# Logits as columns of the first outputs, one routing pass, stores by groups: a mixture-of-experts tail on one core

**Profiler page.** One profiled execution on the slowest core, in us unless ns is written; L12 is line 12 of the kernel. 1 busy time (PEld: TensorE's weight loads), 2 busy tenths in 40 slices (PEclk: granted clock), 3 DMA queues, 4 the chain that ended last, 5 costly groups with the idle time before them and its releaser, 6 DMA issues.

```text
span 212.2 us, 6686 instructions
## 1 busy us (share of the span) xinstructions
PE 197.4 (93%) x2592; PEld 145.6 (69%) x2593; DVE 152.5 (72%) x379; ACT 62.6 (30%) x145; POOL 86.5 (41%) x163
## 2 busy tenths in 40 slices
PE   6899989999999999999999999998999979999970
PEld 6887778888888888888877764434455744458770
DVE  2869998888879887988797643785470561769890
ACT  0311322232222222322322452142030482653510
POOL 2088878445544454564330300468430001121330
PEclk9999999999999999999999999999999999999998
DMA  4999999998886979599959999999400393002696
GB/s 131 264 253 240 290 276 300 254 283 250 232 284 196 305 195 293 155 307 283 299 177 397 424 353 426 432 429 425 185 3 0 119 335 142 2 0 74 243 365 218
DMA packets 22146, 52.18 MB, mean 246 GB/s; under 512 B 4832, under 2 KB 13536, under 8 KB 21088
## 3 DMA queue, kind: packets, MB, share of 16 engines
q1 hardware_dynamic: 18656, 46.48, 66.1%
q10 hardware_dynamic: 3456, 5.25, 9.2%
HBM read 46.99 MB, written 4.72 MB: 244 GB/s over the span
## 4 chain that ended last, share of the span: by engine, by line
PE 80%; DVE 6%; SPq 3%; issue 3%; DMA 3%; ACT 2%; DVEq 0%; ACTq 0%
PE ps L1452 11%; PE ps L1394 11%; PE ps L1475 6%; PE ps L1414 6%; PE ps L1603 5%; PE ps L1622 5%; PE ps L1483 5%; PE ps L1464 4%; PE ps L1428 4%; DMA raw<-rT 3%; PE ps L1493 2%; PE ps L1684 2%; SPq L478 2%; PE ps L1540 2%; PE ps L1794 2%
## 5 line engine op out<-in xcount | busy, mean ns | idle before, releaser
L640 POOL TENSOR_TENSOR kt<-raw,dec_k 128x512 f32<-128x512 f32 x23 | 36.8, 1600 | 38.5 <-PE ps L1394 24.6
L839 DVE TENSOR_TENSOR at<-ps,mask 128x1024 f32<-128x1024 f32 x24 | 29.2, 1218 | 1.0 <-PE ps L1394 1.0
L1157 ACT ACTIVATE xt<-ps 128x384 f32<-128x384 f32 x24 | 11.7, 491 | 61.3 <-PE ps L1483 43.3
L1394 PE MATMUL ps<-rt,kt 48*128 48x128 f32 x384 | 27.9, 284 | 1.4 <-DVE kt L858 0.7
L1394 PEld LDWEIGHTS ps<-rt,kt 48*128 48x128 f32 x384 | 23.4, 187 | 5.6 <-issue 3.3
L632 POOL TENSOR_TENSOR ks<-kn,dec_n 128x384 f32<-128x384 f32 x20 | 22.8, 1140 | 10.4 <-PE ps L1464 10.0
L1452 PE MATMUL ps<-at,vn 128*64 128x128 f32 x384 | 26.3, 279 | 0.0
L1452 PEld LDWEIGHTS ps<-at,vn 128*64 128x64 f32 x384 | 20.5, 136 | 4.7 <-issue 4.5
L1150 ACT ACTIVATE yt<-ps 128x512 f32<-128x512 f32 x24 | 14.4, 598 | 15.8 <-PE ps L1452 15.8
L820 DVE TENSOR_TENSOR rt<-raw,dec_r 128x512 f32<-128x512 f32 x24 | 17.2, 717 | 2.3 <-DMA raw<-rT 2.2
L842 DVE TENSOR_TENSOR rk<-raw 128x512 f32<-128x512 f32 x24 | 17.5, 730 | 0.3 <-PE ps L1428 0.3
(11 more groups left out here) (264 smaller groups left out, 337.7 us busy)
## 6 DMA issues: line engine op xcount, KB each, us to landing
w_first<-w1a SPq DMA_DIRECT2D x8, 768.0 KB, 6.7
w_first<-w2a SPq DMA_DIRECT2D x8, 768.0 KB, 6.6
a_slot<-w1a SPq DMA_DIRECT2D x4, 1536.0 KB, 15.1
x_slot<-w2a SPq DMA_DIRECT2D x3, 1536.0 KB, 14.2
out<-x SPq DMA_DIRECT2D x24, 192.0 KB, 2.3
kn<-k_nat SPq DMA_DIRECT2D x20, 192.0 KB, 5.5
vn<-v_nat SPq DMA_DIRECT2D x20, 192.0 KB, 6.0
raw<-kT ACTq DMA_DIRECT2D x20, 96.0 KB, 3.4
```

Source lines behind the costliest of these rows:

```text
L640: pool.tensor_tensor(kt[b % 2][:], k_raw[b], dec_k[:], ALU.mult).then_inc(kt_ready, 1)
L839: dve.tensor_tensor(at[i][:], scores.rearrange("p (h c) -> p h c", c=C), bcast(mask[:], 1, H), ALU.mult).then_inc(at_ready, 1)
L1394: last = pe.matmul(scores[:, (h * PAIRS + q) * C:(h * PAIRS + q + 1) * C], kt[i][rows, q, :], rt[i][rows, q, :], start=True, stop=True, sk ...
```

**Timings so far.**

- time, median of 3: 215.18 us
- the profiled execution's own time: 213.94 us
- its span: 212.2 us
- PE, DVE, ACT, POOL busy: 93%, 72%, 30%, 41%
- from 167 to 188 us (logits, first outputs, products with slots): PE, DVE busy: 19.08 of 21.00 us, 11.23 us
- from 188 to 206.4 us (second layer): PE, DVE busy: 16.47 of 18.40 us, 16.01 us
- from 206.4 us to the end: PE busy, DMA: 0.00 us, 228 GB/s
- granted clock in the three stretches: 1.00, 1.00, 0.86
- DMA, whole span: 52.18 MB, 246 GB/s mean

**Computes.**

```python
def _moe_ref(x, phi, w1, w2):                 # D=384, E=8, 4 slots per expert: 32 slots, F=1024
    logits = x @ phi
    ...                                        # d: softmax over tokens, slot_out: [32, D] by the experts
    c = np.exp(logits - logits.max(1, keepdims=True))
    c /= c.sum(1, keepdims=True) + 1e-09
    return c @ slot_out                        # the "first outputs", called x2 in the kernel

def _moe2_ref(x, w_skip, w_gate, w1, w2):     # x is the layer's input, 3072 x 384
    do_compute = x @ w_skip > 0
    xc = x[do_compute]
    logits = xc @ w_gate
    e_idx = np.argmax(logits, axis=1)
    gate_w = ...                               # softmax of the logits at e_idx
    for e in range(E):
        h = np.maximum(xc[e_idx == e] @ w1[e], 0.0)
        y[e_idx == e] = gate_w * (h @ w2[e])
    out = x.copy(); out[do_compute] = xc + y
    return out
```

**Change tried.** The ten logit columns stand ahead of the 384 channels in `so4`, and one matmul of 394 columns makes both for a tile. Group g of four tiles writes at column 10g of its banks, so that the logits of earlier groups stay in PSUM to the left of the outputs. When all 24 are copied, VectorE copies the logits out and routes all tiles in one pass; it also sums and inverts the exponentials, as GpSimd did part of before. The product with the slots' outputs (`product_g`) takes four of the first outputs between its three parts; `linear_rows` moves ahead of `hidden(0, 0)`, the count behind `hidden(1, 0)`, and `hidden(2, 0)` behind the first group's `second`. Nine of 24 first outputs are copied by VectorE instead of four. A tile holds every fourth of 512 tokens, by a strided write of `c4`, so that a partition's four tiles are four rows in a row of the output; 9 stores take 1 to 4 tiles each. Some banks are exchanged. The diff, without declarations:

```diff
@@ -51,10 +51,9 @@
     GW = SLOTS + 1
     SIDES = P // PICKS
     AHEAD_RAW = NRAW - 1
-    U_COUNT = 12
-    RL_REP, KEEP = 12, 8
-    U_EARLY, RL_EARLY, RL_EVERY = 5, 10, 3
-    RT = TILES // 2
+    STORED = (2, 4, 8, 12, 16, 20, 22, 23, 24)
+    STORES = len(STORED)
+    SO_REP, KEEP = 12, 8
     assert C == P and B == GE == REP == P // SLOTS and HALVES == 2 and FT == 2 * REP and SIDES == 2
 
     spot = [(nc.sbuf_base + 31) // 32 * 32]
...
@@ -346,11 +346,11 @@
         scores = ps[:, 0:2, :].rearrange("p a n -> p (a n)")
         y_banks = ps[:, YT:YT + 2, 0:PAIRS // 2 * C]
         x_heads = lambda ap: ap.rearrange("p (h d) -> p h d", d=D)
-        outv = out.rearrange("(u p) d -> p u d", p=P)
+        outv = out.rearrange("(g q t) d -> q g t d", q=P, t=GT)
 
         def by_scalar(u):
 
-            return u not in (8, 13, 19, 22)
+            return u not in (1, 3, 5, 7, 9, 11, 13, 19, 21)
 
         n_scalar = sum(by_scalar(u) for u in range(TILES))
 
...
@@ -382,26 +382,34 @@
 
             return bank[(4 if G == 0 else 0) + k]
 
-        def rl_bank(h):
-
-            return bank[5 - h][:, 0:(RT + RL_REP - 1) * NR]
-
+        def x2_ps(u):
+
+            at_col = u // GT * NR + NR
+            return bank[u % GT][:, at_col:at_col + DM]
+
+        def output_ps(u):
+
+            at_col = u // GT * NR
+            return bank[u % GT][:, at_col:at_col + NR + DM]
+
+        logits_ps = ps[:, 0:GT, 0:GROUPS * NR].rearrange("p t (g r) -> p t g r", r=NR)
         so_t_ps = bank[5][:, 0:KD * SLOTS].rearrange("p (k s) -> p k s", s=SLOTS)
         guess_ps = bank[4][0:1, 2 * P:2 * P + E]
         SMALL = 440
         sums_ps, off_ps = bank[4][:, SMALL:SMALL + FT], bank[4][:, SMALL + FT:SMALL + 2 * FT]
         total_ps = bank[4][0:1, SMALL + 2 * FT:SMALL + 2 * FT + 1]
-        norms_ps = bank[5][:, NF - FT:NF]
+        norms_ps = bank[7][:, NF - FT:NF]
         gt_ps = bank[6][:, 0:FJ].rearrange("p (o s) -> p o s", s=SLOTS)
-        m_part_ps, m_ps = bank[5][:, 0:DM], bank[5][:, 0:DM]
+        m_part_ps, m_ps = bank[6][:, 0:DM], bank[6][:, 0:DM]
         g_part_ps = bank[7][:, FJ:FJ + GW]
-        w_part_ps, wx_ps = bank[6][:, 0:DM], bank[7][:, 0:DM]
+        w_part_ps, wx_ps = bank[5][:, 0:DM], bank[7][:, 0:DM]
+        count_ps = bank[6][0:1, 0:TILES * E]
         gx_ps = bank[7][:, 0:P]
         rad_ps, reach_ps = bank[4][0:1, 0:P], bank[1][:, 0:1]
 
         def hidden_bank(g):
 
-            return bank[(4, 6, 5, 7)[g % HB]]
+            return bank[4 + g % HB]
 
         def by_pool(u):
 
...
@@ -587,7 +595,8 @@
                 load_expert(e)
 
             def store(u, n):
-                sp.dma_start(outv[:, u:u + n, :], x2[:, u:u + n, :]).then_inc(stored, 16)
+                g, t = divmod(u, GT)
+                sp.dma_start(outv[:, g, t:t + n], x2[:, u:u + n, :]).then_inc(stored, 16)
 
             def item(ni):
                 for u in range(TILES):
...
@@ -597,11 +606,14 @@
             sp.wait_ge(first_known, 1)
             sp.wait_ge(so_done, 1)
             load_expert(load_first_expert(sp))
-            for u in range(TILES):
-                sp.wait_ge(*((y_pool, evacuated[u][1]) if by_pool(u) else evacuated[u]))
-                store(u, 1)
+            first = 0
+            for end_ in STORED:
+                sp.wait_ge(y_dve, sum(not by_pool(u) for u in range(end_)))
+                sp.wait_ge(y_pool, sum(by_pool(u) for u in range(end_)))
+                store(first, end_ - first)
+                first = end_
             ni = routed_work(sp, expert, item)
-            sp.wait_ge(stored, fixed(ni * (16 * TILES)))
+            sp.wait_ge(stored, fixed((ni - 1) * (16 * TILES) + 16 * STORES))
             sp.sem_inc(finished, 1)
 
         @block.gpsimd
...
@@ -725,22 +737,13 @@
 
             pool.wait_ge(opened_ready, 1)
             settle(pool.tensor_scalar(closed[:], opened[:], -1.0, 1.0, ALU.mult, ALU.add))
-            pool.wait_ge(route_exp, 1)
-            pool.tensor_tensor(rs4[:], ra[:, :, 0:E // 2], ra[:, :, E // 2:E], ALU.add).then_inc(gate_sum, 1)
-            pool.wait_ge(gate_sum, 1)
-            pool.tensor_tensor(rs2[:], rs4[:, :, 0:E // 4], rs4[:, :, E // 4:E // 2], ALU.add).then_inc(gate_sum, 1)
-            pool.wait_ge(gate_sum, 2)
-            pool.tensor_tensor(rs1[:].unsqueeze(2), rs2[:, :, 0:1], rs2[:, :, 1:2], ALU.add).then_inc(gate_sum, 1)
-            pool.wait_ge(gate_sum, 3)
-            pool.tensor_scalar(rs1[:], rs1[:], EPS, None, ALU.add).then_inc(gate_sum, 1)
             pool.wait_ge(columns_ready, 1)
             pool.wait_ge(positive_ready, 1)
             pool.tensor_tensor(lin[:], gts[:, :, 0:SLOTS], bcast(positive[:], 2, SLOTS), ALU.mult).then_inc(lin_ready, 1)
-            pool.wait_ge(gate_sum, 5)
+            pool.wait_ge(gate_sum, 1)
             pool.tensor_tensor(gate[:], routed[:], bcast(rs1[:], 2, E), ALU.mult).then_inc(gate_ready, 1)
-            pool.wait_ge(near2_ready, 2)
-            settle(pool.tensor_tensor(exp_any[:], near[:], near2[:], ALU.add))
-            settle(pool.tensor_scalar(exp_any[:], exp_any[:], 0.5, None, ALU.is_gt))
+            pool.wait_ge(near_ready, 1)
+            settle(pool.tensor_scalar(exp_any[:], near[:], 0.5, None, ALU.is_gt))
             settle(pool.tensor_tensor(exp_any[:], exp_any[:], closed[:], ALU.mult))
             settle(pool.tensor_tensor(exp_index[:], exp_any[:], index[:], ALU.mult))
             pool.tensor_scalar(exp_flag[:, 0:E], exp_any[:], 0.5, None, ALU.is_gt).then_inc(indexed, 1)
...
@@ -918,8 +921,9 @@
 
             def low_of_c(g):
                 dve.wait_ge(chi_ready, g + 1)
-                dve.scalar_tensor_tensor(out=c4[:, g * GN:(g + 1) * GN], in0=c_hi[g % 2][:], scalar=mu[:, 0:1],
-                                         in1=bank[6 + g % 2], op0=ALU.mult, op1=ALU.add).then_inc(c4_ready, 1)
+                by_place = lambda ap: ap.rearrange("p (q t) -> p q t", t=GT)
+                dve.scalar_tensor_tensor(out=c4[:, g * GN:(g + 1) * GN].rearrange("p (t q) -> p q t", t=GT), in0=by_place(c_hi[g % 2][:]),
+                                         scalar=mu[:, 0:1], in1=by_place(bank[6 + g % 2]), op0=ALU.mult, op1=ALU.add).then_inc(c4_ready, 1)
 
             def take_h1t(G):
                 for k in range(2):
...
@@ -962,43 +966,46 @@
             dve.tensor_scalar(first_expert[:], first_rank[:], -1.0, float(E), ALU.min, ALU.add).then_inc(first_known, 1)
 
             dve.wait_ge(sohi_ready, 1)
-            dve.scalar_tensor_tensor(out=so4[:, 0:DM], in0=so_hi[:, 0:DM], scalar=lam[:, 0:1], in1=bank[3][:, 0:DM],
+            dve.scalar_tensor_tensor(out=so4[:, NR:NR + DM], in0=so_hi[:, NR:NR + DM], scalar=lam[:, 0:1], in1=bank[3][:, 0:DM],
                                      op0=ALU.mult, op1=ALU.add).then_inc(so4_ready, 1)
             dve.wait_ge(sohi_ready, 2)
-            dve.scalar_tensor_tensor(out=so4[:, DM:DM + NR], in0=so_hi[:, DM:DM + NR], scalar=lam[:, 0:1],
+            dve.scalar_tensor_tensor(out=so4[:, 0:NR], in0=so_hi[:, 0:NR], scalar=lam[:, 0:1],
                                      in1=bank[2][:, 0:NR], op0=ALU.mult, op1=ALU.add).then_inc(so4_ready, 1)
             link(dve.tensor_scalar(first_rank[:], first_rank[:], -1.0, None, ALU.min))
             dve.tensor_tensor(opened[:], rank[:], first_rank[:, 0:1].to_broadcast([1, E]), ALU.is_equal).then_inc(opened_ready, 1)
-            low_of_c(5)
-
-            def route(h):
-                tiles = slice(h * RT, (h + 1) * RT)
-                rl = rl_bank(h)[:, 0:RT * NR].rearrange("p (u r) -> p u r", r=NR)
-                lg = rl[:, :, 0:E]
-                dve.wait_ge(rl_done, h + 1)
-                link(dve.tensor_reduce(rc[:, tiles], lg, AX, ALU.max))
-                link(dve.tensor_tensor(rb[:, tiles], lg, bcast(rc[:, tiles], 2, E), ALU.is_equal))
-                dve.tensor_tensor(ra[:, tiles], lg, bcast(rc[:, tiles], 2, E), ALU.subtract).then_inc(route_shift, 1)
-                link(dve.tensor_tensor(rb[:, tiles], rb[:, tiles], bcast(prio[:], 1, RT), ALU.mult))
-                dve.tensor_scalar(rd[:, tiles], rl[:, :, E:E + 1].squeeze(2), 0.0, float(2 * E), ALU.is_le, ALU.mult)
-                link(dve.tensor_reduce(rc[:, tiles], rb[:, tiles], AX, ALU.max))
-                link(dve.tensor_tensor(rc[:, tiles], rc[:, tiles], rd[:, tiles], ALU.add))
-                dve.tensor_tensor(routed[:, tiles], rb[:, tiles], bcast(rc[:, tiles], 2, E), ALU.is_equal).then_inc(routed_ready, 1)
 
             def take_x2(u):
                 dve.wait_ge(x2_done, u + 1)
-                dve.tensor_copy(x2[:, u, :], bank[u % 4][:, 0:DM]).then_inc(x2_dve, 1)
+                dve.tensor_copy(x2[:, u, :], x2_ps(u)).then_inc(x2_dve, 1)
 
             by_vector = [u for u in range(TILES) if not by_scalar(u)]
-            by_expert = lambda h: bank[5][0:1, h * RT * E:(h + 1) * RT * E].rearrange("p (u e) -> p e u", e=E)
-            route(0)
             take_x2(by_vector[0])
-            dve.wait_ge(count_done, 1)
```

(122 more changed lines are left out.)

**Effect.** The kernel now needs 1.7% more time.

The changed kernel took 218.24 us (median; 217.72 to 220.31 in 4 runs) against 215.07 us before beside it: 1.0171 times the time, 95% interval 1.0110 to 1.0231. Repeated later it was 1.0107 (1.0013 to 1.0202).

A forecast was written before the change was run, and what follows sets the result against it. In the last 45 us, TensorE bounds up to the first product, VectorE and TensorE share the second layer, stores set the end. Net 0.4 us before the end plus 1.4 and 0.2 us there: 2.0 us, so 213.2 us (211.0 to 215.1).

The forecast's parts named there:

- the start of the columns: Slots' outputs ready to the first matmul of `columns_of_g`: forecast to come about 2.9 us earlier.
- the stretch behind it: First matmul of `columns_of_g` to the first of `columns_of_picked`: forecast to move by 0.
- The logit matmuls and the wait for routing are saved (3.6 us): Ahead of the slot product on TensorE: 24 logit products, 2.2 us, and a 1.40 us wait for routing go.
- the weights' landing sets the product's end: Slot product's last third needs weights landing at about 174.1 us; the product then ends near 175.1 instead of 178.9.
- ScalarE's three copies ahead of the product take back 0.9 us: Behind the slot product: ScalarE copies three outputs before it takes the product, so 0.9 us is taken off.
- Routing costs 2.5 us on the path: Ahead of VectorE's second-layer work: one pass 3.0 us, gate sums 0.8 us; 2.5 us on the path, idle spells absorbing the rest.
- The forecast's way to the other side: Routing whole on the path, with the gate wait before the second hidden block: updates 2.5 us later, 215.7 us; slower 0.10.
- The tail gains 1.6 us: Stores at the end: nine instead of 17 leave no queue lag, 1.4 us off, plus 0.2 us from larger transfers.

The follow-up runs named there:

- all outputs first: All 24 first outputs made before the slot product's last third, VectorE routing right after its last copy, nine stores kept; ratio 1.0064 (1.0022 to 1.0106) to the old kernel.

**Why the prediction was wrong.**

It forecast 213.2 us, 2.0 us faster; the kernel took 218.24 us, 1.7% slower (1.1% in a repeat). The main cause is that the new order leaves TensorE standing in two new places, 3.4 us in all, where the old order had one wait of 1.40 us: 1.26 us for the slot product that ScalarE copies only behind three outputs, and 2.10 us for the picked weights that VectorE copies only behind the routing pass. Behind the first gap the TensorE clock fell to 0.50 (1.2 GHz) in all three traces that have it, for 3.4 us or more, which added 1.4 to 2.7 us to the next stretch. With the first gap removed, by ScalarE taking the product first, the kernel took 215.55 us, 1.0009 times the time before the change (1.0064 in a repeat). With the second one removed too, by routing half of the tiles in an earlier idle spell of VectorE, it took 0.9923 times the old time in its short executions.

Term by term, from the two traces, the forecast missed by 1.6 us on the start of the columns, 1.1 us on the stretch behind it, 1.2 us on routing and 1.8 us on the stores; the updates themselves went 0.8 us better. That makes 4.9 of the 5.0 us between forecast and measurement.

- **The logit matmuls and the wait for routing are saved (3.6 us), and the weights' landing sets the product's end: right in kind.** Both are gone from the trace. The slot product ended 8.8 us after the slots' outputs were ready instead of 11.6, so 2.8 us earlier where 3.8 was forecast (3.5 us earlier in the repeat), and its last third began as its weights landed, 6.9 us after their issue, having waited 0.61 us. In the sum the landing took nothing off: it allowed 3.8 us, more than the 3.6 saved.
- **ScalarE's three copies ahead of the product take back 0.9 us: the cause was seen, the size missed.** The wait was 1.26 us, and behind it the clock fell: the linear part took 2.70 us for 14 matmuls instead of 1.48. Five idle matmuls in that gap, with the product copied as late as ever, kept the clock at 1.00 and shortened the next stretch by 1.36 us. The three copies moved behind the product brought the start of the columns 3.4 us ahead of the old kernel's, more than the 2.9 us of the forecast. So the step that failed first is that this was priced as a delay only, and that the clock was taken to stay up.
- **Routing costs 2.5 us on the path: mechanism right, size too small.** From the picked columns to the first update it took 9.11 us instead of 5.40, 3.71 us more. VectorE's nine operations took 2.9 us as forecast (190.90 to 193.83), the gate sums 0.8 us; the idle time that was to absorb some of it lay elsewhere, since TensorE stood idle for 2.10 us in the middle of it. With 1.9 us of routing work done twice, the first update came 2.1 us later; nothing was absorbed. This gap too let the clock fall in some executions: in two of the six traces that have it.
- **The forecast's way to the other side** was routing whole on the path, at 215.7 us. It named one of the two gaps, and not the clock.
- **The tail gains 1.6 us: wrong.** The 17 issues in 9.55 us were read as 0.56 us each, by a queue whose lag sets the end. One of them took 1.44 us, the other sixteen 0.33 to 0.46 us. The queue did end 2.0 us behind the last update, but the DMA engines were full by then: 368 GB/s at a share of 1.03 after the last update before the change, 402 GB/s at 1.00 after, with 1.3 and 1.5 MB moved from there on. So fewer issues brought no byte forward. The grouped stores alone, on the old kernel, gave 0.9967 of its time (0.9916 to 1.0018), and the end came 5.92 us behind the last update, 5.81 before. In the new order grouping does save 0.5 to 0.6 us against 24 single stores (6.42 and 6.66 us to the end instead of 5.90 to 6.16), most likely because there one issue of 1.55 to 1.70 us, behind which the DMA engines ran dry (share 0.05 to 0.07), starts 2 us ahead of the last update; in the old kernel the like issue came 7.6 us ahead of it. Why one issue takes so long is open.
- **What the profiled execution adds:** 3.7 us of its 6.4 us of extra span arose before any edited work ran. A stall of 1.51 us in the attention and the half clock for 3.4 us behind it make about 3.2 us of that (an estimate: 1.51 and half of 3.4). The same program again had no such stall, yet began the expert layer 2.5 us later than the old kernel's trace. That start scattered by 4.0 us among traces with identical work ahead of it, the old kernel with grouped stores at 134.9 us among them, so this is not charged to the change. With the old kernel itself traced only once, a small part that belongs to the new program can't be ruled out.
- **How often the old order lets the clock fall:** its one trace, with a mean clock of 0.996, shows none, and that isn't typical. Traces without a fall before the last update had a mean clock of 0.990 to 0.996, those with one 0.965 to 0.986; of 64 further executions of the old kernel 30 were at 0.986 or below, of nine of the changed kernel six. So falls are common in both; that the new order makes them more frequent is likely from the gap of 1.26 us, but nine executions don't show it.

The Trainium skill (TensorE: Matmul & The Clock Gate, Part 1: The HAM clock gate) says that the clock has two levels and follows how busy the array has recently been. The traces agree: only 1.00 and 0.50 were granted, and each fall between the slots' outputs and the last update began in a gap of TensorE of 1.26 us or more, or within 2.1 us behind one. The same gap doesn't always bring one: the gap of 1.26 us did in three traces of three, one of 2.17 us in two of two, the one of 2.10 us in two of six, and the old order's of 1.4 us in one of two.

The routing pass in two halves, the first in VectorE's wait for the slot product, with the product taken first, gave 0.9923 of the old kernel's time (0.9875 to 0.9971) over the shorter executions of both; the medians of all executions are equal (215.45 and 215.41 us). It took 22.1 us from the slots' outputs to the first update, against 24.2 us in the old kernel and 27.7 us in the changed one. So merging the logits into the outputs saves about 2 us on this stretch; the order around it undid that.

**What to carry to other kernels.**

A matmul that goes away may have been filling a wait: list, for every wait of TensorE in the new order, what is left to run in it and price the clock with it. Work taken off one engine's path and put behind another's last input must be priced where it lands; half of it placed in an idle spell was worth more than the cheaper single pass. Before counting on fewer DMA issues, look at the DMA share at that time: with the engines full to the end, fewer issues brought nothing here; a single long issue behind which the share falls to almost 0 does cost time, if it comes shortly before the end.

**What was not expected of the hardware.**

Gaps of 1.3 to 2.2 us on TensorE were enough to see the clock at 0.50 for 3.4 or 6.8 us, and not in every execution: the same kernel ran in 216.38 us with a mean clock of 0.996 and in 219.50 us with 0.969. Idle matmuls of the identity in the gap (ten records in 1.27 us, eighteen in 2.25 us) kept it up.

In each of the three traces with one store per tile, one issue of 24 took 1.44, 1.55 or 1.70 us where most took 0.33 to 0.46 us, and the share of the DMA engines fell to 0.05 to 0.07 for half a microsecond behind it. In the three traces with nine stores looked at for this (the changed kernel, the old one with grouped stores, all outputs first) there was no such spell: the longest issues, 1.0 to 1.2 us, came while the engines' share was 0.96 or more.

Logits of all groups kept in the banks of the outputs tie the engines together: the program lets a half of them be read only when no output in those four banks is being copied or written, and the split version adds a wait of TensorE for it. In its trace that wait cost nothing.
